# The order of high and low parts in the turns of an output projection

### What does this kernel compute?

```python
# 16384 tokens, d_model 192, d_ff 1536
rms = np.sqrt(np.mean(x * x, axis=-1, keepdims=True) + 1e-06)
xn = x / rms * rms_g
g = xn @ w_gate
silu = g * (1.0 / (1.0 + np.exp(-g)))
val = xn @ w_val
return (silu * val @ w_out).astype(np.float32)
```

### Which lines change?

The loop over the two parts goes outside the loop over the blocks. In a turn the two high pairs of matmuls come first and the two low pairs second; before, each block's high pair was followed by its own low pair. Banks, columns, waits and the matmuls that carry the semaphore stay as they were.

```diff
             def project_blocks(gs, k, left):
 
-                for g in gs:
-                    for part in range(2):
+                for part in range(2):
+                    for g in gs:
                         for m in range(2):
                             j = 2 * (k % 2) + (k // 2 + m) % 2
                             rows, cols = slice(m * DB, (m + 1) * DB), slice(j * P, (j + 1) * P)
```

### What did one profiled run look like?

One profiled execution on the slowest core, in us unless ns is written; L12 is line 12 of the kernel. 1 busy time (PEld: TensorE's weight loads), 2 busy tenths in 40 slices (PEclk: granted clock), 3 DMA queues, 4 the chain that ended last, 5 costly groups with the idle time before them and its releaser, 6 DMA issues.

```text
span 1254.0 us, 31965 instructions
## 1 busy us (share of the span) xinstructions
PE 1244.6 (99%) x13200; PEld 1230.1 (98%) x13200; DVE 1009.8 (81%) x1501; ACT 624.2 (50%) x1264; POOL 46.3 (4%) x79
## 2 busy tenths in 40 slices
PE   8999999999999999999999999999999999999998
PEld 6999999999999999999999999999999999999998
DVE  8999988888888887888787787877887878888643
ACT  5555554645445555444564445544445454455543
POOL 2000000000000000000000000000000000000000
PEclk9999999999999999999999999999999999999999
DMA  9112223423443323433233434234433334341230
GB/s 265 73 45 65 76 59 96 114 80 99 109 108 89 108 83 105 112 97 101 81 99 108 109 89 115 76 104 113 108 90 88 93 105 108 93 118 43 74 76 14
DMA packets 71302, 118.73 MB, mean 95 GB/s; under 512 B 7614, under 2 KB 51007, under 8 KB 71035
## 3 DMA queue, kind: packets, MB, share of 16 engines
q1 hardware_dynamic: 70268, 114.53, 33.8%
q10 hardware_dynamic: 894, 2.20, 0.7%
HBM read 80.53 MB, written 33.82 MB: 91 GB/s over the span
## 4 chain that ended last, share of the span: by engine, by line
PE 94%; DVE 3%; issue 1%; ACT 1%; DMA 1%; POOL 0%; ACTq 0%; DVEq 0%
PE up_ps L989 60%; PE out_ps L1028 23%; PE out_ps L1032 10%; DVE h L838 1%; DMA x_first<-in_x 1%; DVE prod L264 0%; DVE h_lo L871 0%; PE out_ps L913 0%; ACT xn L478 0%; DVE xT L700 0%; DVE y L266 0%; ACT xn L505 0%; DVE y L264 0%; ACT taps L486 0%; POOL inv_rms L401 0%
## 5 line engine op out<-in xcount | busy, mean ns | idle before, releaser
L989 PE MATMUL up_ps<-xT,w_hi 64*128 64x512 f32 x4608 | 815.7, 389 | 2.2 <-DVE h L838 1.4
L989 PEld LDWEIGHTS up_ps<-xT,w_hi 64*128 64x128 f32 x4608 | 537.0, 184 | 8.5 <-issue 3.8
L989 PE MATMUL up_ps<-xT,w_lo 64*128 64x512 f32 x2304 | 508.0, 387 | 0.0
L1028 PE MATMUL out_ps<-wo,h_hi 64*128 64x384 f32 x3072 | 457.1, 353 | 0.1
L594 ACT ACTIVATE h_hi<-h 128x512 fp32r<-128x512 f32 x380 | 240.4, 633 | 404.5 <-DVE h L838 404.3
L1032 PE MATMUL out_ps<-wo,h_lo 64*128 64x192 f32 x3072 | 438.3, 247 | 0.0
L838 DVE TENSOR_TENSOR h<-up_ps,silu 128x512 f32<-128x512 f32 x384 | 264.5, 689 | 183.5 <-ACT silu L575 181.5
L1032 PEld LDWEIGHTS out_ps<-wo,h_lo 64*128 64x128 f32 x3072 | 369.9, 187 | 0.2
L1028 PEld LDWEIGHTS out_ps<-wo,h_hi 64*128 64x128 f32 x3072 | 365.0, 184 | 1.6 <-issue 0.5
L575 ACT ACTIVATE silu<-up_ps 128x512 f32<-128x512 f32 x384 | 226.5, 590 | 173.6 <-PE up_ps L989 170.1
L871 DVE TENSOR_TENSOR h_lo<-h,h_hi 128x512 fp32r<-128x512 f32 x384 | 262.6, 684 | 23.0 <-ACT h_hi L594 22.1
(11 more groups left out here) (94 smaller groups left out, 271.1 us busy)
## 6 DMA issues: line engine op xcount, KB each, us to landing
xT<-x_turned SPq DMA_DIRECT2D x162, 256.0 KB, 5.1
x_buf<-in_x SPq DMA_DIRECT2D x30, 960.0 KB, 4.8
x_turned<-raw SPq DMA_DIRECT2D x216, 96.0 KB, 2.0
result<-last SPq DMA_DIRECT2D x31, 384.0 KB, 2.4
taps<-in_weight_gen SPq DMA_DIRECT2D x1, 3136.0 KB, 19.4
xT<-xT SPq DMA_DIRECT2D x9, 256.0 KB, 3.8
raw<-in_moe_w_gate SPq DMA_DIRECT2D x6, 192.0 KB, 10.0
raw<-in_moe_w_val ACTq DMA_DIRECT2D x6, 192.0 KB, 10.5
```

What stands on the lines that cost most here:

```text
L989: mm = nc.tensor.matmul(ps[:, banks, :], w[rows, s, cols], xT[rows, t, s, part, :], start=(at == 0), stop=ends)
L1028: nc.tensor.matmul(out_ps[:, j, 0:2 * D], h_hi[rows, g % HB, cols], wo[rows, g, :, :].rearrange("p a d -> p (a d)"), start=(g == 0 and k < ...
```

### How long did it take before?

| what | value |
|---|---|
| time, median of 3 runs | 1256.06 us (1254.83 to 1256.54) |
| the profiled execution's own time | 1255.77 us |
| its span | 1254.0 us |
| tensor engine, matmuls: busy | 1244.6 us, 99% of the span |
| tensor engine, weight loads: busy | 1230.1 us, 98% |
| vector engine busy | 1009.8 us, 81% |
| scalar engine busy | 624.2 us, 50% |
| granted clock of the tensor engine | 1.00 |
| matmuls with `h_hi` (L1028) | 3072, mean 353 ns each |
| matmuls with `h_lo` (L1032) | 3072, mean 247 ns each |

### What happened to the run time?

Change in run time: +0.43%.

The kernel took 1260.68 us in the median of five runs (1260.55 to 1261.95), against 1255.65 us before (1254.83 to 1256.54). The ratio is 1.0043 with a 95% interval of 1.0031 to 1.0054, so the change costs 5.0 us by the medians, clear of noise.

A forecast was written before the change was run, and what follows sets the result against it. The tensor engine was taken to bound the whole kernel; two long and two short slots a turn, about 0.57 us before and after, over 768 turns sum to near zero, giving 1256.5 us, 8 times in 10 between 1248 and 1270 us.

The forecast's parts named there:

- the tensor engine bounds the output runs: Whole kernel: the chain of waits is 94% tensor engine, output-run lines hold 23% and 10%; any change there reaches the end.
- a low pair is too short to cover the next load: Steady output run: the next high pair's load starts with the low pair, leaving 0.03 us of weight load uncovered.
- a low slot is worth 0.11 us and a high slot 0.17 us: Output-run turns: slots keep these lengths whoever follows, so a turn takes about 0.57 us before and the same after.
- the sum ends with the run: Only the 768 output-run turns were summed, to near zero; no term for the matmuls behind a run.
- the slower side: Two short pairs in a row lose a load cushion: 0.02 us a turn, 15 us, 1271 us; slower by over 0.2%: 0.30.
- back-to-back high pairs could cover more load: Output-run turns: adjacent high pairs gain some 0.005 to 0.01 us a turn; chance of faster by over 0.2%: 0.25.

The follow-up runs named there:

- three turns of four: Against the kernel before: order high, high, low, low in the first three turns of each run, old order in the last; 1258.71 us against 1255.27, ratio 1.0030.
- the fourth alone: Against the kernel before: order high, high, low, low only in the last turn of each run, old order in the first three; 1258.61 us, ratio 1.0027.

### Why was the prediction right in its range and wrong in its likeliest case?

Some words first. An output run is 16 pairs of matmuls in four turns of four; a high pair is 384 columns wide, a low pair 192. The hidden pairs, 512 columns wide, belong to the product that follows, and the change does not touch them. A slot is the time a pair holds its rows, taken from the starts of the weight loads.

The main cause of the 5.0 us: in the changed order the same pairs hold the engine longer, above all the hidden pairs behind each run. Of the 32.9 ns lost per run, 22.2 lie in the ten hidden slots behind it (2282.7 to 2304.9 ns) and 10.8 in the run's eight low slots (866.7 to 877.5), in the second of two low pairs side by side. The eight high slots of the run add up to the same (1404.2 and 1404.1 ns). Over the 185 runs measured that is 4.1 and 2.0 us, together 6.1, where the two profiled executions differ by 5.8 us from their first hidden matmul on and the medians by 5.0.

What in the order brings the larger part is narrowed down, not isolated. The two low pairs side by side are not enough: with high, low, low, high, which keeps them so but parts the high pairs of a turn, the low slots cost as much (876.6 ns), yet the kernel took 1251.73 us, since its high slots (1390.4) and its hidden slots (2267.2) are shorter than in either the old order or the change. With low, low, high, high, which puts the high pairs of a turn together again, it took 1256.68 us; with the change, 1260.68 us. Two more kernels ended each run alike, in one turn of high, low, low, high: behind three turns of the old order it took 1252.89 us, behind three turns of the change 1261.82 us. No order that kept the high pairs of a turn apart was slower than the old one at the same widths, and every one that joined them was. But joined high pairs do not always slow what stands next to them: with low, low, high, high the hidden slots right behind two high pairs took 2277.5 ns, less than in the old order, and with low pairs widened to 288 columns joined high pairs were shorter themselves (1367.8 ns a run instead of 1396.2), while the hidden slots took 38 ns more.

**That the tensor engine bounds the output runs and any gain or loss there reaches the end**: right. Its share of the chain is 94% before and after.

**That a low pair is too short to cover the next load, and then holds its rows for about 0.11 us**: right, 108 ns. The Trainium skill, "TensorE: Matmul & The Clock Gate", section "LDWEIGHTS (loading the stationary operand)", gives a load as its columns over 1.2 in ns, whatever the number of rows; for the 128 columns here that is 107 ns, an estimate. The trace agrees with a slot of 108 ns.

**That a low slot is worth 0.11 us and a high slot 0.17 us "whoever follows, since all the loads have one shape"**: this is the step that failed. A slot depends on its neighbours, by little each: a second low slot took 111 ns and not 108, and the high slots of a settled turn 180 and 174 ns, where the old order has 176 or 177 and high, low, low, high has 171 and 177. The turns of the change, settled, add up to 573 ns (180 + 174 + 108 + 111), against 569 for 176 + 108 + 177 + 108; the first two turns of the run are closer, so that the mean is 2.7 ns a turn. With 768 turns, a few ns are already beyond 0.2%, which the prediction said itself; it could not tell them from rows with two decimals.

**That the sum ends with the run**: a term left out. The ten hidden slots behind a run went from 2282.7 to 2304.9 ns, 22 of the 33 ns lost per run; the 16 output slots lost 11. Hidden pairs settle to 227 ns after three slots in the old order and after seven in the change.

**That the slower side would come from two short pairs in a row losing a cushion for the loads, 0.02 us a turn**: the direction was right, and so was a part of the reason, but its size was far too large. The second low slot costs some 3 ns more, 10.8 ns a run or 2.7 ns a turn instead of 20: the whole loss inside the run, and one third of all. The rest has another reason. With low pairs widened to 288 columns, so that every load was covered, the new order was still 3.0 us slower than the old (1291.16 against 1288.19 us). And with the low pairs side by side but the high ones apart the kernel was faster than before, by 3.4 us (1251.73 against 1255.18 us).

**That back-to-back high pairs could cover more load, 0.005 to 0.01 us a turn won**: not seen. The second high slot of a turn is some 2 ns shorter than in the old order and the first one up to 4 ns longer, together the same.

**The numbers**: 1256.5 us was forecast as the likeliest, with no change clear of 0.2%; 1260.68 us lies inside the range of 1248 to 1270 us, on the side that had a chance of 0.30. The range is over four times as wide as the effect, so that the time fell inside it says little for the working. The price for the slower side, 0.02 us a turn or 1271 us, lay outside the range.

What stays open is how the order reaches the hidden pairs, and why joined high pairs go with the loss. In low, low, high, high and in high, low, low, high the cycle of long and short pairs is the same; two high pairs meet on one bank in the first, and across the border of a turn, with a wait and another bank between them, in the second. Whether the bank, its columns or the border is what helps was not parted, as the wait guards the bank and could not be taken away by itself. That the two low pairs add into the same columns is ruled out: with the second of them in other columns the changed kernel took 1260.61 us. For the high pairs this was not tried. How a pair can slow another one seven slots later is not shown by the records either; the granted clock stood at 1.00 in the kernels compared (0.999 in three of them).

### What carries over to other kernels?

In a stream of matmuls that never idles, a pair's time is not its own: judge an order by the distance from load to load over the reordered stretch and over the stretch behind it, since one kernel's run got 24 ns shorter in another order while the matmuls that followed took 38 ns more. Where a short matmul leaves the next load uncovered, end a run with a long one (2.1 us won here in one turn of four) and part two long ones of a turn by the short ones, which won 3.4 us in all; but try it, as the same end cost time behind another order. Where a change acts hundreds of times, an effect below the second decimal of a timeline decides, and a forecast of no change should be held with care.

### What did the runs show of the hardware that was not expected?

Long matmuls in an unbroken stream do not run at one pace. Pairs of 512 columns settle at 227 ns, but took 228 to 236 ns for seven slots behind a run of the change, the same figures to 1 ns in nearly all of 185 runs, though the load of each but the first stood ahead by a whole slot, longer than a load record (184 ns). The Trainium skill, "TensorE: Matmul & The Clock Gate", section "Back-to-back issue gap", gives some 216 ns for 512 columns at the full clock as the gap of an isolated matmul; its formula would make 162.5 ns of 384, an estimate. The slots here, each of two matmuls on the two row halves, are 227 to 236 and 171 to 180 ns, so the trace is slower by 5 to 11%.

Effects of two partial changes did not add up: three turns of four cost 3.4 us, the fourth alone 3.3 us, all four 5.0 us.

The spacing of the two row halves moves in the pairs behind a pause of the engine and then lasts (17 ns and 57 ns in the two kernels compared, 30 to 70 in others). It makes weight loads look 91% or 98% busy, and changed the time of a run by no more than 1 ns between groups of four runs and more in the traces before and after.
